# Two large transfers instead of eight small ones around the block inverses, through padded matrices in DRAM

**Trace summary.** The page is one execution under the profiler, slowest core; times in us unless marked ns, Lnnn a source line. Parts: engine busy times, 40 slices in busy tenths (PEclk is TensorE's granted clock), DMA queues, the critical chain, the costliest instruction groups (busy, mean ns, idle before and its releaser), DMA issues.

```text
span 1010.2 us, 29202 instructions
## 1 busy us (share of the span) xinstructions
PE 897.3 (89%) x10418; PEld 666.9 (66%) x10418; DVE 679.3 (67%) x1658; ACT 485.7 (48%) x1080; POOL 266.3 (26%) x647
## 2 busy tenths in 40 slices
PE   3379789898998989369999999998999999999998
PEld 2268779888887878258777787776545454554544
DVE  5859669898898877678987978877743323333331
ACT  3236456576665745347736738455523232323212
POOL 2625545767867672300000000001101010010000
PEclk9559889999999999779999999999999999999999
DMA  7378665645545440178527447387301010110000
GB/s 166 73 171 226 179 167 109 158 98 125 121 90 111 86 110 19 47 243 296 190 96 253 188 144 268 123 272 289 125 1 63 1 63 13 51 34 28 23 9 31
DMA packets 214805, 122.69 MB, mean 121 GB/s; under 512 B 161648, under 2 KB 199536, under 8 KB 214672
## 3 DMA queue, kind: packets, MB, share of 16 engines
q1 hardware_dynamic: 136368, 68.41, 24.0%
q10 hardware_dynamic: 75232, 43.07, 15.6%
q0 software_dynamic: 3072, 9.44, 2.9%
HBM read 69.63 MB, written 26.87 MB: 96 GB/s over the span
## 4 chain that ended last, share of the span: by engine, by line
PE 45%; DVE 16%; SPq 10%; issue 9%; POOL 8%; DVEq 4%; DMA 4%; ACT 3%; another core or an unknown queue 0%; ACTq 0%; POOLq 0%
PE psum L1712 21%; PE psum L1731 7%; SPq L702 4%; SPq L683 3%; PE psum L1647 3%; DVE arena L1285 3%; PE psum L1660 3%; DVE arena L1204 3%; POOL arena L545 3%; POOL arena L542 3%; DVE arena L1297 2%; DVE arena L1275 2%; DMA arena<-blocks 2%; DVEq L1290 2%; DVEq L1282 1%
## 5 line engine op out<-in xcount | busy, mean ns | idle before, releaser
L1712 PE MATMUL psum<-arena 128*128 128x512 f16 x972 | 212.4, 379 | 0.4 <-DVE arena L1348 0.4
L1712 PEld LDWEIGHTS psum<-arena 128*128 128x128 f16 x972 | 95.0, 98 | 112.5 <-DVE arena L1348 0.8
L1647 PE MATMUL psum<-arena 128*128 128x128 f16 x2232 | 146.2, 220 | 10.4 <-DVE arena L1270 3.7
L1647 PEld LDWEIGHTS psum<-arena 128*128 128x128 f16 x2232 | 133.1, 98 | 29.6 <-issue 13.6
L1660 PE MATMUL psum<-arena 128*128 x744 | 141.6, 326 | 3.9 <-DVE arena L1275 3.4
L810 POOL DMA_INDIRECT arena<-y_sorted,arena x24 | 22.7, 947 | 455.1 <-PE psum L1647 281.7
L1396 DVE SCALAR_TENSOR_TENSOR arena<-psum,arena 128x512 f32<-128x512 f32 x36 | 27.0, 751 | 141.6 <-PE psum L1712 141.6
L877 ACT ACTIVATE arena<-psum 128x256 f16<-128x256 f32 x144 | 52.0, 379 | 87.3 <-PE psum L1485 86.5
L1660 PEld LDWEIGHTS psum<-arena 128*128 128x128 f16 x744 | 68.3, 97 | 37.4 <-issue 6.5
L1003 ACT ACTIVATE arena<-psum 128x256 f16<-128x256 f32 x124 | 47.2, 380 | 88.7 <-PE psum L1647 85.9
L1204 DVE SCALAR_TENSOR_TENSOR arena<-arena 128x384 f16<-128x384 f32 x128 | 73.9, 620 | 5.4 <-ACT arena L834 3.3
(11 more groups left out here) (236 smaller groups left out, 1809.6 us busy)
## 6 DMA issues: line engine op xcount, KB each, us to landing
arena<-arena SPq DMA_DIRECT2D x62, 384.0 KB, 3.2
arena<-in_moe_w_dram ACTq DMA_DIRECT2D x57, 384.0 KB, 4.1
arena<-inverses SPq DMA_DIRECT2D x24, 512.0 KB, 5.1
arena<-in_moe_w_dram SPq DMA_DIRECT2D x16, 384.0 KB, 4.6
y_sorted<-arena ACTq DMA_DIRECT2D x31, 192.0 KB, 3.6
x_sorted<-arena SPq DMA_DIRECT2D x7, 768.0 KB, 6.0
arena<-in_k_dram SPq DMA_DIRECT2D x24, 192.0 KB, 4.1
arena<-in_v_dram ACTq DMA_DIRECT2D x24, 192.0 KB, 3.5
```

Source lines behind the costliest of these rows:

```text
L1647: last = nc.tensor.matmul(psum[:, n % 2, fc * P:fc * P + P], w1[:, at:at + P], xT16[:, s, y, kc * P:kc * P + P], start=(i == 0), stop=(i = ...
L1712: last = nc.tensor.matmul(psum[:, 2 + 3 * (f % 2) + m, :], up_weight(w, m, kc, f), x16[:, par, kc, x, :], start=(i == 0), stop=(i == len(t ...
```

**Old kernel.**

| what | value |
|---|---|
| median of 3 runs | 1013.38 us |
| the profiled execution, its time | 1012.03 us |
| its span in the trace | 1010.2 us |
| mean granted clock of TensorE | 0.953 |
| busy shares of the span | PE 89%, DVE 67%, ACT 48%, POOL 26% |

**Computes.**

```python
for t in range(S):
    y[:, :, t] = einsum('bhd,bhde->bhe', q[:, :, t], state)
    v_old = einsum('bhde,bhd->bhe', state, kt)          # kt: the normalised key
    state = state + bt * einsum('bhd,bhe->bhde', kt, vt - v_old)
```

**Change tried.** The DRAM tensors get a layout in which a matrix of 128 rows of `row` numbers takes 128*row + 128 numbers. With this padding the distance from one diagonal block to the next is the same (16*row + 16) inside a matrix and from the last block of a matrix to the first of the next. So "block m of all matrices" is a regular pattern with one stride, and the same memory can be read as matrices or as a list of blocks.

- "block out": 2 transfers a tile, each of 64 partitions. Each writes the 64x64 square on the diagonal in pieces of 256 bytes (8 heads x 64 rows), where before only the 16x16 blocks were written.
- "block in": one transfer a tile into half of `nb`'s partitions, in pieces of 64 bytes; there are four semaphores for it and not two.
- "inv out": 2 transfers a pair, one for each of the two forms, each with all 128 partitions, in pieces of 32 bytes.
- "inv in": once a tile as before, in pieces of 512 bytes (one per head and row).
- SP's `BEGIN`: "block in" of tiles 0, 2 and 4 are new and come right behind their keys; "block out" 5, "block in" 4 and 5 now come ahead of "inv out" 2 and "inv in" 2; "inv in" 3 has left the list, so that it comes in SP's slot 10, behind "w" 4 to 9, "k" 10 to 12 and "block out" 6; "w" 4 and 5 move from ahead of "inv out" 0 to behind "inv in" 2.
- The clearing takes 4 transfers of one tile's matrices each, and POOL and DVE wait for two "block in" semaphores where they waited for one.

```diff
+        def matrices_and_blocks(name, n, row, dtype):
+            flat = nc.dram_tensor(name, (n * (P * row + P),), dtype, kind="Internal").ap()
+            matrices = flat.rearrange("(n q) -> n q", n=n)[:, 0:P * row].rearrange("n (p w) -> n p w", p=P)
+            blocks = flat.rearrange("(m q) -> m q", m=n * NB)[:, 0:SB * row].rearrange("m (r w) -> m r w", r=SB)
+            return matrices, blocks
+        keys_of, key_blocks = matrices_and_blocks("keys_of", 4 * H, P, fp32)
...
+        inverses, inv_blocks = matrices_and_blocks("inverses", 4 * H, 2 * P, fp16)
...
             "SP": [("k", 0), ("k", 1), ("k", 2), ("k", 3), ("k", 4), ("k", 5), ("k", 6), ("block out", 0), ("block out", 1),
-                   ("block in", 1), ("block out", 2), ("k", 7), ("block out", 3), ("k", 8), ("block in", 3), ("w", 4), ("w", 5),
-                   ("inv out", 0), ("inv in", 0), ("inv in", 1), ("block out", 4), ("k", 9), ("inv out", 2), ("inv in", 2),
-                   ("inv in", 3), ("block out", 5), ("block in", 5)],
+                   ("block in", 0), ("block in", 1), ("block out", 2), ("k", 7), ("block out", 3), ("block in", 2), ("block in", 3),
+                   ("k", 8), ("inv out", 0), ("inv in", 0), ("inv in", 1), ("block out", 4), ("k", 9), ("block out", 5),
+                   ("block in", 4), ("block in", 5), ("inv out", 2), ("inv in", 2), ("w", 4), ("w", 5)],
...
                 if what == "block out":
-                    if pair >= 2:
-                        sp.wait_ge(block_in[pair % 2], 16 * (pair // 2))
-                    for j in range(P // SB):
-                        at = slice(SB * j, SB * j + SB)
-                        sp.dma_start(blocks16[pair % 2, j, t % 2].rearrange("h r c -> r h c"),
+                    need(sp, block_in[t % 4], 16 * (t // 4))
+                    for n in (0, 1):
+                        at = slice(HP * n, HP * n + HP)
+                        sp.dma_start(keys_of[t % 4, at, :, at],
                                      na[at, t % 2, :, :, at].rearrange("p g r c -> p (g r) c")).then_inc(block_out[t % 2], 16)
-                if what == "block in" and t % 2 == 1:
+                if what == "block in":
                     pair = t // 2
-                    n = P // SB * 16 * (pair + 1)
-                    sp.wait_ge(block_out[0], n)
-                    sp.wait_ge(block_out[1], n)
+                    sp.wait_ge(block_out[t % 2], 32 * (pair + 1))
                     need(sp, fo_ok, 2 * (pair - 1))
-                    sp.dma_start(nb[:, pair % 2].rearrange("p r c -> p (r c)"),
-                                 blocks16[pair % 2].rearrange("j a h r c -> (j a h) (r c)")).then_inc(block_in[pair % 2], 16)
+                    sp.dma_start(nb[HP * (t % 2):HP * (t % 2) + HP, pair % 2], key_blocks[t % 4]).then_inc(block_in[t % 4], 16)
                 if what == "inv out" and t % 2 == 0:
...
-                    for j in range(P // SB):
-                        at = slice(SB * j, SB * j + SB)
-                        sp.dma_start(inverses[pair % 2, at, :, :, :, at].rearrange("r a h x c -> (a h) x r c"),
-                                     fo[at, pair % 2]).then_inc(inv_out[pair % 2], 16)
+                    for x in (0, 1):
+                        sp.dma_start(inv_blocks[pair % 2, :, x], fo[:, pair % 2, x]).then_inc(inv_out[pair % 2], 16)
                 if what == "inv in":
...
-                    sp.dma_start(ddt[:, t % 4].rearrange("p g r x c -> p (g r x c)"),
-                                 inverses[pair % 2, :, t % 2].rearrange("p h x c -> p (h x c)")).then_inc(inv_in[t % 4], 16)
+                    sp.dma_start(ddt[:, t % 4].rearrange("p g r x c -> p (g r) (x c)"), inverses[t % 4]).then_inc(inv_in[t % 4], 16)
```

More of the change, by code:

```diff
@@ L241, in delta_moe_kernel @@
         block_out = [sem(f"block_out{i}") for i in range(2)]
-        block_in = [sem(f"block_in{i}") for i in range(2)]
+        block_in = [sem(f"block_in{i}") for i in range(4)]
         inv_out = [sem(f"inv_out{i}") for i in range(2)]
@@ L670, in step @@
                         sp.wait_ge(zero_ok, 2)
-                        for i in range(2):
-                            sp.dma_start(inverses[i].rearrange("p a h x c -> p a (h x c)"),
-                                         zeros.unsqueeze(1).to_broadcast([P, 2, 2 * H * P])).then_inc(clear_in, 16)
+                        for i in range(4):
+                            sp.dma_start(inverses[i], zeros.rearrange("p (h w) -> p h w", h=H)).then_inc(clear_in, 16)
                 if what == "block out":
@@ L774, in step @@
                 if what == "F1" and t % 2 == 1 and pair > 0:
-                    pool.wait_ge(block_in[pair % 2], 16 * (pair // 2 + 1))
+                    for u in (t - 1, t):
+                        pool.wait_ge(block_in[u % 4], 16 * (u // 4 + 1))
                     eliminate(pool, nc.gpsimd, pair, range(1, 8))
```

18 lines of the change are left out of this document (11 added, 7 removed).

**Estimate beforehand.** The prediction saw PE waiting for inverses out of DRAM, delayed by a loop through SP's in-order issue queue. Gains of 1.4 + 12.2 + 1.5 = 15.1 us gave 996.9 profiled, 998.3 median, range 994 to 1003 (60%).

**After the run.** Run time went down by 1.0%.

| | before | after |
|---|---|---|
| median (us) | 1012.96 of 6 runs (1009.83 to 1015.79) | 1002.09 of 6 runs (998.9 to 1005.81) |
| profiled execution, its span | 1012.03, 1010.2 | 1003.53, 1001.7 |
| ratio of times, 95% interval | | 0.9899 (0.9874 to 0.9924) |

The change wins 10.9 us in the medians; the forecast was 15.1, and 1002.09 lies just inside the upper end of its range of 994 to 1003. The two profiled executions are 8.5 us apart in span, and it is these 8.5 that the traces can explain.

The account below looks back on a forecast made before the run.

Parts of the forecast that it names:

- The forecast's step: SP's in-order queue: 8 "inv out" issues delay "inv in" 4 and "block in" 7, which in turn delays tile 6.
- the forecast's 12.2: P40 of tiles 4 and 6: both stops and their slow clock go, 6.3 + 5.9 = 12.2 us.
- Part 5: SP's new order: "inv in" 3 exposed, charged nothing; a stop up to 2 us, with slow clock 4, if delayed.
- transfers are the bound, not issues: Rival, 10%: at 25 ns a piece "inv out" takes 8.3 us, short stops each time; about 1011 us, no change.
- The term: First "inv out": 6.2 us from issue to landing against 7.6, so P40 of tile 0 gains 1.4 us.
- if P40 of tile 3 stops: Sign of being wrong: PE stops at tile 3's P40, which was due at 92.78 us.
- The late 1.5 us: PE's small waits for inverses after 160 us, 2.6 us in all, of which 1.5 were counted as gained.
- half is absorbed: Rival, 12%: DVE or ACT sets 15 us a slot, not 13.6; 5.6 us and the late gain vanish: 1005 us.
- Parts 2 to 4: Keys out in 2 transfers landing in 3 us, blocks in by tile like 4.1, inverses in by 512-byte pieces 5.1.
- In time that SP has: SP's stream: "block in" waits about 2 us for keys out to land, in time SP has to spare.

Follow-up runs that it names:

- f4: e1 with "inv out" again in 8 transfers of 512 pieces, in the new layout; 1004.75 us, ratio 0.9916.
- e1: The changed kernel with "inv in" 3 back in SP's first list, right behind "inv in" 2; 1001.87 us, ratio 0.9902.
- f1: The changed kernel's transfers with the old order of SP's first list; 999.6 us, ratio 0.9862.
- f2: e1 with "inv out" ahead of "block in" in each of SP's slots; 1002.9 us, ratio 0.9901.
- f3: f2 with weight loads 4 and 5 and two clearing writes put ahead of the first "inv out"; 999.57 us, ratio 0.9866.
- e2: The kernel before with only "inv in" 3 taken out of SP's first list and left to the loop; 1012.72 us, ratio 1.0019.
- e4: The kernel before with only the keys' part of the change, "block in" by tile included; 1007.04 us, ratio 0.9963.
- e3: The kernel before with only the inverses' part of the change, in the old order; 1005.55 us, ratio 0.9945.
- g1: f1 with the scatter of a chunk's first two tiles one slot later, out of the elimination's slot; 997.21 us, ratio 0.9853.
- g3: The changed kernel with only the clearing writes two slots later; 998.48 us, ratio 0.9853.

**Why the prediction was right, and where it was wrong.**

**The direction was right, tile 4 was right by luck only.** The forecast's step was that 8 issues hold SP, that "inv in" 4 and "block in" 7 stand behind them, and that this loops into tile 6. The change does win time, each half of it some, and with the number of issues alone put back (f4) tile 0's stop returns. Tile 6's stop went in every kernel with both halves and 2 issues: 0.7 to 1.1 us are left of 4.40. Tile 4's did not. The forecast had "inv in" 4 start "at 99 at the latest" and land at 105.6, with P40 due at 106.3. It started at 98.10, took 10.2 us where 6.6 was forecast, and landed at 108.3. PE did not stop because tile 3's stop had made it late already. In e1, f1 and f2, which have no stop at tile 3, tile 4 stops for 3.7 to 6.1 us. So the 11.14 us of this stretch, close as they are to the forecast's 12.2, are partly the other side of the 8.17 us lost before it. From the first to the seventh B the change wins 3.0 us where 12.2 was forecast (e1: 6.2).

The step behind it is the one that fails in Part 5 too. The forecast left both SP's times and P40's due time at tile 4 as they were in the old rows, which holds only if a gain at the start moves them together. In e1 PE moved by 3.0 us, to 103.33, and "inv out" of pair 2 hardly did: 91.11 where it was 91.33.

The rival "transfers are the bound, not issues" is refuted in the price it rested on, 25 ns a piece: the start gained 4 us where it had 0.7 lost, and a piece cost about 9.5 ns (below). How much of the kernel's whole gain is the number of issues stays open, since f4 and e1 can't be told apart in time.

The Trainium skill's page "DMA: Bandwidth & Descriptors", section "Issuing engines are not separate DMA queues", was weighed in the prediction. Its rule that starting a DMA is usually small beside the DMA does not hold for these transfers: an issue of f4 took 0.65 us (5.18 for 8), and the like transfer of the kernel before landed after 2.3. The same section says that all DMAs run on the same 16 engines and interleave, whoever starts them. That sentence would have been the better warning. The start of f3 agrees with it, where weight loads and clearing writes put ahead of "inv out" made its two issues hold SP for 3.39 us and not 1.33 (f1, with the weight loads alone ahead, has 1.30).

**The start was mis-sized, 4.25 us against 1.4.** The term was "inv out" in 6.2 us from first issue to landing. Measured, it is at most 4.6 (42.77 to 47.40), below even the 5.3 that the prediction gave as its lower bound. The term had added 256 pieces on each engine in a row at 17 ns, 4.4 us. GB/s after, in 40 slices of 42.8 to 47.4 us, against the earlier trace rows:

```profile
GB/s 0 0 0 0 0 0 0 0 39 66 57 55 54 54 51 52 60 54 53 53 55 54 54 55 54 55 53 55 46 9 145 0 0 0 0 0 0 0 0 0
```

The bytes start 1.0 us after the issue and flow at about 54 GB/s, where the old bursts had 30 to 38. By an estimate from this row, 16 pieces of 32 bytes at 54 GB/s are 9.5 ns a piece, and 256 of them 2.4 us. So the bursts of the earlier trace rows were not the speed of the pieces: small transfers one by one went slower, and summing their length counted that eight times. Then the first "inv in" landed 4.3 us after its issue and not 5.2, a gain that the forecast had at nothing.

The 4 us are firm at P40 of tile 0, which comes between 51.76 and 52.15 in every kernel that has 2 "inv out" issues, but for f3 (55.81 before). The first B behind it comes between 67.65 and 70.70 in the same kernels, so the 4.25 us counted there are one sample.

**Part 5 failed: "I charge nothing" for "inv in" 3.** This is the largest error, 8.17 us. The prediction had it start "about 83" behind tile 6's keys at 80.3, with P40 due at 92.78, and said that "all three times move together with the start". The keys did move, by the start's 4.25 us, to 76.08, and P40 was due at 88.7 (94.51 - 5.82). SP's queue did not. It was 3.4 us behind the keys already when it came to "block out" 6 (79.45), through issues of 2.55 and 3.06 us; then "block out", key, weight and clearing took 7.9 us (79.45 to 87.33) where I had priced 2.7. Together that is 8.6 us late. The landing after 7.2 us was within the "88 to 91" from 83. e2 shows the other side: with the start not gained, nearly the same "inv in" 3 costs 1.12 us. The price of a stop was too low as well: 5.82 us of idling, with its slow clock, made a slot of 21.9 where its neighbours take 13 to 14. The prediction did name it: "if P40 of tile 3 stops" was one of its signs of being wrong.

Behind it lies an assumption that stands in no single part: that the length of an issue is a constant. The earlier trace rows had the hint, 5.85 us for 8 "inv out" issues "undisturbed and 7.09 with other traffic", and I used it only as a price of the old form. The change itself made the traffic denser. The DMA share rose from 0.79 to 0.90 from 60 to 110 us, and from 0.48 to 0.58 from 150 to 400. The keys' part, with four times the bytes out, has the larger share in it: e4 stands at 0.90 and 0.54, e3, with 64 pieces in place of 8 on each engine for "inv in", at 0.85 and 0.48.

**The late 1.5 us: right waits, no gain.** The waits for inverses past 160 us went as forecast. POOL's routing slots took their place, 17.1 and 17.3 us in the second and third of them, which had been 15.5, and the granted clock from 150 to 400 us fell from 0.99 to 0.97, so that this stretch gave 0.14. It is the rival "half is absorbed" in small: another engine, POOL and then by g1 ACT, sets these slots. Its price of 5.6 us was too high, and DVE, which it named, was not the one.

**Parts 2 to 4.** Keys out land in 2.7 us (3 in the forecast) in the median, but in 6.5 in the full stretch from 60 to 110. Blocks in take 6.3 in the median where I had 4.1, and inverses in 6.9, inside the bounds of 4.1 to 7.4; but where it counted, at tile 4, the 10.2 us were far outside them. "In time that SP has" was true in the kernel as changed, and false in e1, where "block in" 6 waited 1.0 us with "inv out" behind it.

**The sum.** By medians the forecast missed by 3.8 us, by the profiled executions by 6.6 (8.5 against 15.1). That it was no more is luck in part: 2.9 too little at the start and 1.2 from the tail, which the change doesn't touch, stand against 8.2, 1.1 and 1.4 too much in the three stretches between. That tail varied between 601.6 and 605.8 us over the profiles of this study, so it carries no cause. What was not tried: an issue order that keeps both the early inverses and a light queue, with the weights held back as a whole. What stays open is why an issue gets long, and so why "inv in" takes 7 to 10 us around tile 4 in every kernel with the changed transfers.

**What to carry to other kernels.**

Price a DMA issue by rows with the traffic that it will meet after the change, not by the quiet row: an in-order issuing engine passes each longer issue on to all that stands behind it. When a change makes fewer issues but more bytes or pieces, look for the transfer with a due time that comes behind bulk traffic: moving that transfer alone handed the stop to the next one (e1), and moving bulk writes to a later place let it land 3 us earlier (g3), though no shorter time was shown. A stop that is gone is no proof of an earlier landing: compare the landing and the due time one by one, since a stop further ahead hides the ones behind it. And when the start of a pipeline gains, draw every due time again; a queue with its own pace does not move with it.

**What the runs showed of the hardware that was not expected.**

- A transfer with 2048 pieces of 32 bytes costs SP no more to start than one with 512: 0.66 us each (1.32 for two) against 0.65 (5.18 for eight in f4) and 0.73 (5.85 for eight before). Two such transfers landed within 4.6 us of the first issue.
- An issue has no fixed length. The same pair of "inv out" issues took 1.32, 2.68, 3.76, 4.77 and, in g3, 5.44 us; two "block in" issues in g1 took 6.09 us at 65.36, while the DMA share stood at 1.
- Many small pieces in one transfer go faster than in several: 54 GB/s with 2048 pieces of 32 bytes each, 30 to 38 in bursts of 512.
- Two kernels with the same instructions up to a point had stops of 6.13 and 0.71 us behind it (f1, g1), 3.0 us of the difference being PE's own time and 2.4 the landing, and the runs of one kernel spread over up to 10 us (e4). Where the DMA engines are full, one profile's stop is a sample and not a constant.
